# Turning x by VectorE block transposes and transfers instead of TensorE, and tokens of the gated layer in another order

## The chip, the cores and the metric

The kernel runs on one core of a Trainium2 chip. The metric is the device time of one execution in microseconds (us), as the median of several runs. One execution is profiled as well; its trace has a start and a duration for each instruction of the five engines (PE is TensorE, with PEld its weight loads, DVE is VectorE, ACT is ScalarE, POOL is GpSimd, SP is SyncE, which only issues transfers here) and for each transfer.

## The reference

Three layers follow each other over 3072 tokens (4 batches of 768) of 384 channels (8 heads of 48), all in float32:

```
for t in range(S):                                   # linear attention, per batch and head
    y[t] = r[t] @ (state + outer(u * k[t], v[t]))
    state = w[t][:, None] * state + outer(k[t], v[t])
x = attn_out as (3072, 384)
xn = x / sqrt(mean(x * x) + 1e-6) * rms_g            # gated layer
x1 = (silu(xn @ w_gate) * (xn @ w_val)) @ w_out      # d_ff 1536
r = relu(x1 @ w_in); out = (s * r * r + b) @ w_out2  # squared layer, d_ff 2048
```

## The kernel before

The tokens are taken in NSB = 6 stages of T = 512, each of two blocks of TB = 256, each block of C = 2 chunks of P = 128. Stage s of the attention runs beside the gated layer of stage s - 1: every engine's program goes through GROUPS = 36 numbered steps k, and in step k it first does its part of one group of the gated layer (`gated(s - 1, k)`) and then its part of the attention (`attention(s, k)`). The groups (`gate_group`) are gate 0, value 0, gate 1, value 1, out 0, gate 2, value 2, out 1 and so on up to out 11; a gate or value group is 9 matmuls of 128x512 (three tiles of channels k, KT = 3, each as three products of high and low parts, since every float32 operand is split in two fp32r parts `_hi` and `_lo`), and an out group 9 too. Stage 0 of the attention has nothing beside it. After stage 5 comes one gated layer alone, and then the squared layer (`squared_phase`).

The attention of a stage ends so. In step 24 TensorE does `attend(s, 0)` and in step 26 `attend(s, 1)` for the two blocks; VectorE adds the own-token part (`attention_out`, L921, into `y_sb[n]`, tokens on partitions, 384 channels along the row), ScalarE squares and sums (`square`), GpSimd makes the inverse root (`inverse_root`), VectorE multiplies (`normalise`, L945; block 0 in step 26, block 1 in step 28, behind `gated`).

The gated layer wants x with channels on partitions. In step TURN_AT = 29 TensorE transposes y (`turn_x`, L548): for each of the three tiles k and four chunks one 128x128 transpose into PSUM (`level_ps`, `mix_ps`), with channel 3i + k of y on partition i (`y_sb` read with a stride of three words). ScalarE copies the three results times the gain to `x_raw` (`x_out`, L720, semaphore `xe_done`). In step 33, when the last value group no longer reads x, ScalarE rounds `x_raw` to `x_hi` (`upper_x`, L726), and in step NEXT_AT = 34 VectorE makes `x_lo = x_raw - x_hi` (`lower_x`, L959). TensorE's first gate group of the next gated layer waits for `x_lo` tile by tile. Stage 0 does it without `x_raw`: `first_x` (L713) and `first_lower_x` (L952) read PSUM directly.

All transfers of the later stages are issued by SP, in a fixed order, each behind its own wait: for each stage the stores of an earlier gated layer's result (`store`, x1 to DRAM, three of 256 KB), natural k and r (`load_natural`), next keys, queries, values and decays. An SP wait that isn't met holds everything behind it. The last three of a stage are `load_queries(s + 1, 1)`, `load_values(s + 1, 1)` and `load_natural(2s + 2)`. The first stage loads `R` of both blocks, the unit matrix `eye` (rows of 512 bytes) and the `masks` (rows of 160 bytes) on ScalarE's own queue.

Other users of what the change touches: TensorE's `level` and `turn_keys` wait for `xe_done` before they overwrite PSUM that `x_out` reads; GpSimd's `own_values` overwrites `y_sb` and waits for `xt_done` (the transposes of TensorE); `x1_out_of_psum` (L769, ScalarE) copies the gated layer's output.

## Time and profile before

| | |
|---|---|
| time, median of 3 runs | 1022.48 us (1021.54 to 1025.43) |
| the profiled execution's own time | 1021.45 us |
| its span in the trace | 1019.3 us |
| TensorE busy | 996.5 us, 98% |
| VectorE, ScalarE, GpSimd busy | 523.2, 331.4, 266.2 us |
| data moved | 66.12 MB, mean 65 GB/s |

Matmuls are pipelined: one of 512 columns shows 0.39 us, but the next starts 0.23 us later, so what an instruction takes of TensorE is read from the starts of its neighbours. A stage takes some 97 us, the gated layer alone 73 us, the squared layer 66 us for each 512 tokens. The busy shares are averages; which transfer or engine matters in a stage is read from the timeline of that stage.

### The profile page before, as it was taken

How to read it: one execution, taken by the hardware profiler on the slowest of the kernel's cores; microseconds unless marked ns; L12 is line 12 of the kernel's file. 1: busy time of each engine (PE TensorE's matmuls, PEld its weight loads, DVE VectorE, ACT ScalarE, POOL GpSimd, SP SyncE). 2: the span in 40 equal slices, each digit the busy share in tenths (PEclk: the TensorE clock that was granted, in tenths of full speed). 3: DMA queues.
4: the chain of work that ended last, by engine and by line, in shares of the span. 5: the costliest groups of instructions: out<-in, count | busy, mean ns of one | idle time of the engine just before them, and what ended most of it. 6: DMA issues, size and time to landing. Idle time of an engine off the chain costs nothing.

```text
span 1019.3 us, 24567 instructions
## 1 busy us (share of the span) xinstructions
PE 996.5 (98%) x10614; PEld 863.9 (85%) x10614; DVE 523.2 (51%) x702; ACT 331.4 (33%) x565; POOL 266.2 (26%) x189
## 2 busy tenths in 40 slices
PE   5899999999999999999999999999999999999998
PEld 5778888888888888888888888898998989989898
DVE  6889836763776477547742225506327054161340
ACT  1442332233223312231323445505226043151340
POOL 4555723551454156316710550000000000000000
PEclk9999999999999999999999999999999999999999
DMA  7570240114013301420104311001010010100000
GB/s 265 163 285 10 83 161 32 49 46 158 33 48 96 138 5 48 147 88 3 49 3 176 103 32 63 0 24 39 17 46 0 23 39 8 54 0 15 15 8 23
DMA packets 21978, 66.12 MB, mean 65 GB/s; under 512 B 2944, under 2 KB 6272, under 8 KB 20608
## 3 DMA queue, kind: packets, MB, share of 16 engines
q1 hardware_dynamic: 21312, 63.65, 17.8%
q8 instruction: 73, 1.20, 0.5%
q10 hardware_dynamic: 576, 1.13, 0.3%
q14 instruction: 17, 0.14, 0.0%
HBM read 55.34 MB, written 9.44 MB: 64 GB/s over the span
## 4 chain that ended last, share of the span: by engine, by line
PE 87%; DVE 1%; issue 0%; ACT 0%; DVEq 0%
PE o_ps L1319 15%; PE o_ps L570 14%; PE value_ps L558 13%; PE gate_ps L558 13%; PE level_ps L47 10%; PE mix_ps L1319 5%; PE gate_ps L47 5%; PE value_ps L47 5%; PE level_ps L430 4%; PE level_ps L504 2%; PE mix_ps L504 2%; PE level_ps L482 1%; PE level_ps L548 0%; PE level_ps L446 0%; PE level_ps L466 0%; PE mix_ps L466 0%
## 5 line engine op out<-in xcount | busy, mean ns | idle before, releaser
L1393 DVE SCALAR_TENSOR_TENSOR sqr<-relu,sb_col 128x512 f32<-128x512 f32 x96 | 72.3, 753 | 216.9 <-ACT relu L1351 216.9
L1108 POOL TENSOR_TENSOR R<-R,arena 128x512 f32<-128x512 f32 x72 | 115.6, 1622 | 196.6 <-PE level_ps L430 175.8
L979 DVE TENSOR_TENSOR u_raw<-value_ps,u_raw 128x512 f32<-128x512 f32 x66 | 45.5, 690 | 126.2 <-PE value_ps L558 126.2
L751 ACT ACTIVATE u_raw<-gate_ps 128x512 f32<-128x512 f32 x72 | 43.0, 598 | 183.4 <-PE gate_ps L558 183.4
L1319 PE MATMUL o_ps<-wt_hi,g_lo 128*128 128x384 f32 x288 | 96.2, 334 | 0.0
L1319 PE MATMUL o_ps<-wt_hi,g_hi 128*128 128x384 f32 x288 | 96.2, 334 | 0.0
L1319 PE MATMUL o_ps<-wt_lo,g_hi 128*128 128x384 f32 x288 | 96.2, 334 | 0.0
L758 ACT ACTIVATE u_hi<-u_raw 128x512 fp32r<-128x512 f32 x66 | 41.7, 632 | 145.6 <-DVE u_raw L979 145.6
L570 PE MATMUL o_ps<-u_hi,wo_hi 128*128 128x512 f32 x216 | 88.4, 409 | 0.0
L558 PE MATMUL value_ps<-x_hi,w_hi 128*128 128x512 f32 x216 | 85.5, 396 | 0.0
L558 PE MATMUL gate_ps<-x_hi,w_hi 128*128 128x512 f32 x216 | 84.7, 392 | 0.7 <-DVE x_lo L952 0.7
L570 PE MATMUL o_ps<-u_hi,wo_lo 128*128 128x512 f32 x216 | 84.5, 391 | 0.0
L570 PE MATMUL o_ps<-u_lo,wo_hi 128*128 128x512 f32 x216 | 84.4, 391 | 0.0
L558 PE MATMUL value_ps<-x_lo,w_hi 128*128 128x512 f32 x216 | 84.1, 390 | 0.0
L558 PE MATMUL value_ps<-x_hi,w_lo 128*128 128x512 f32 x216 | 84.1, 389 | 0.0
L558 PE MATMUL gate_ps<-x_hi,w_lo 128*128 128x512 f32 x216 | 84.1, 389 | 0.0
L558 PE MATMUL gate_ps<-x_lo,w_hi 128*128 128x512 f32 x216 | 84.1, 389 | 0.0
L867 DVE TENSOR_TENSOR K<-K,arena 128x512 f32<-128x512 f32 x72 | 71.5, 1005 | 22.4 <-PE level_ps L430 20.8
L987 DVE TENSOR_TENSOR u_lo<-u_raw,u_hi 128x512 fp32r<-128x512 f32 x66 | 71.0, 1075 | 15.5 <-ACT u_hi L758 15.2
L430 PEld LDWEIGHTS level_ps<-R,K 64*64 64x64 f32 (+1 forms) x3584 | 55.7, 138 | 21.0 <-issue 10.4
L1398 DVE SCALAR_TENSOR_TENSOR g_lo<-sqr,sb_col,g_hi 128x512 fp32r<-128x512 f32 x96 | 71.6, 746 | 0.8
L430 PE MATMUL level_ps<-R,K 64*64 64x32 f32 (+1 forms) x3584 | 59.4, 222 | 11.6 <-DMA R<-rT 6.5
(166 smaller groups left out, 2132.0 us busy)
## 6 DMA issues: line engine op xcount, KB each, us to landing
kr_nat<-kr SPq DMA_DIRECT2D x10, 1152.0 KB, 6.5
K<-kT SPq DMA_DIRECT2D x12, 512.0 KB, 3.9
arena<-wT SPq DMA_DIRECT2D x12, 512.0 KB, 6.7
R<-rT SPq DMA_DIRECT2D x10, 512.0 KB, 4.0
w_raw<-wgv SPq DMA_DIRECT2D x12, 384.0 KB, 6.2
v_sb<-v SPq DMA_DIRECT2D x12, 384.0 KB, 5.2
x_scratch<-x_sb SPq DMA_DIRECT2D x18, 256.0 KB, 2.3
x_raw<-x_scratch SPq DMA_DIRECT2D x6, 768.0 KB, 4.3
```

Of the source, the lines that this page charges most:

```text
L47: mm = pe.matmul(ps, w[:, cols], x[:, k], start=(k == 0 and w is win_hi and x is x_hi), stop=(k == KT - 1 and w is win_lo))
L430: mm = pe.matmul(pairs_ps(s, blk)[i * SUB:i * SUB + keys, h * Q + q, blk * HALF:(blk + 1) * HALF], K[blk][rows, first_key:first_key + keys ...
L558: mm = pe.matmul(ps[:], w[:, f, j, k], x[:, k], start=(k == 0 and w is w_hi and x is x_hi), stop=(k == KT - 1 and w is w_lo))
L570: mm = pe.matmul(o_ps[j][:], w[:, f, j * P:(j + 1) * P], x[:, f % 2], start=(f == 0 and w is wo_hi and x is u_hi), stop=(f == F1 - 1 and w ...
L751: act.activation(u[:, f % 2], gate_ps[:], ACT.Silu).then_inc(silu_done, 1)
L867: dve.tensor_tensor(k, k, decay(blk, l, 1), ALU.mult).then_inc(kmul_done, 1)
L979: dve.tensor_tensor(u[:, f % 2], value_ps[:], u[:, f % 2], ALU.mult).then_inc(u_done, 1)
L987: dve.tensor_tensor(u_lo[:, f % 2], u[:, f % 2], u_hi[:, f % 2].bitcast(F32), ALU.subtract).then_inc(ulo_done, 1)
L1108: pool.tensor_tensor(q, q, decay(blk, l, 0), ALU.mult).then_inc(rmul_done, 1)
L1319: mm = pe.matmul(o_ps[t][:, 0:DM], g[:, f, t * P:(t + 1) * P], w[:, f], start=(f == 0 and g is g_hi and w is wt[0]), stop=(f == F2 - 1 and ...
L1393: dve.scalar_tensor_tensor(out=sq[f % 2][:], in0=relu[f % 2][:], scalar=sb_col[:, 0:1], in1=relu[f % 2][:], op0=ALU.mult, op1=ALU.mult).th ...
L1398: dve.scalar_tensor_tensor(out=g_lo[:, f], in0=sq[f % 2][:], scalar=sb_col[:, 1:2], in1=g_hi[:, f].bitcast(F32), op0=ALU.add, op1=ALU.subt ...
```

## The change

In stages 1 to 5 TensorE no longer turns x. VectorE transposes each chunk of y in blocks of 32 by 32 (`turn`, two instructions for a block of two chunks, straight behind `normalise` and, for block 0, behind the attention_out of block 1). Each 32x32 block is then right in itself but lies on the partitions of its tokens' group of 32 instead of its channels'. So SP stores the block of tokens to a DRAM scratch (`store_turned`, 3 transfers, semaphore `y_stored`) and loads it back with groups of 32 partitions exchanged (`load_turned`, 4 transfers, one for each quarter of the partitions, semaphore `x_in`), all in contiguous pieces of 64 words, 256 bytes. `x_raw` is the place of both. The gain is now multiplied in `upper_x` and again in `lower_x`, which becomes a scalar_tensor_tensor. The copy `x_out` and the semaphore `xe_done` go. Channels lie on partitions in their plain order (k * 128 + i), and the gate and value weights are laid out for that on the host. The tokens of a stage stand in another order in x (group of 32 within the chunk first, then chunk); stage 0, which stays on TensorE, writes its transposes into that order, and `x1_out_of_psum` restores the plain order.

```diff
 X1_BUFS = 3
+QUAD = P // 32
...
 TOP_AT = 18
-TURN_AT, NEXT_AT = 29, 34
+UPPER_AT, NEXT_AT = 33, 34
...
     return 2 * (blk + 1) if s == 0 else 2 * (s + 2)
+def by_quadrant(ap, n):
+    return ap.rearrange("p (a n j) -> p a n j", a=QUAD, j=32)[:, :, n]
+def of_block(ap, blk):
+    return ap.rearrange("p (a b f) -> p a b f", a=QUAD, b=2)[:, :, blk]
...
     return KT * (s + 1) + k + 1
-def attention_and_gated_phase(nc, block, a, whole, first, x1_dram, x1_out, x_hi, x_lo, const_in_squared, level_ps, mix_ps, gate_ps,
+def attention_and_gated_phase(nc, block, a, whole, first, x1_dram, y_dram, x1_out, x_hi, x_lo, const_in_squared, level_ps, mix_ps, gate_ps,
...
         return (first_y_ps if s == 0 else y_ps)[n]
-    def turned_ps(s, k, blk=1):
-        return o_ps[k] if s == 0 and blk == 0 else tail_ps[k]
+    def turned_ps(k, blk):
+        return o_ps[k] if blk == 0 else tail_ps[k]
...
     gate_done, value_done, out_done = sem("gate_done"), sem("value_done"), sem("out_done")
-    near_done, far_done, kt_out, sq_done, xe_done = (
-        sem("near_done"), sem("far_done"), sem("kt_out"), sem("sq_done"), sem("xe_done"))
+    near_done, far_done, kt_out, sq_done = sem("near_done"), sem("far_done"), sem("kt_out"), sem("sq_done")
+    y_turned, y_stored, x_in = sem("y_turned"), [sem(f"y_stored{i}") for i in range(2)], [sem(f"x_in{i}") for i in range(2)]
...
         wait(eng, st_done, turned(n))
+    def turned_quadrants(blk):
+        return x_raw[:].rearrange("p k (q b f) -> p k q b f", q=QUAD, b=2)[:, :, :, blk]
...
             sp.dma_start(v_sb[blk][:], a["v"][2 * s + blk]).then_inc(v_in[blk], 16)
+        def store_turned(s, blk):
+            wait(sp, y_turned, CH * (s - 1) + C * blk + C)
+            wait(sp, x_in[blk], QUAD * (s - 1) * 16)
+            for k in range(KT):
+                sp.dma_start(y_dram[blk, k], turned_quadrants(blk)[:, k]).then_inc(y_stored[blk], 16)
+        def load_turned(s, blk):
+            wait(sp, y_stored[blk], KT * s * 16)
+            for q in range(QUAD):
+                sp.dma_start(turned_quadrants(blk)[32 * q:32 * q + 32].rearrange("p k q f -> p (k q) f"),
+                             y_dram[blk, :, :, q].rearrange("k (a i) f -> i (k a) f", a=QUAD)).then_inc(x_in[blk], 16)
...
                     load_decay(s + 1, blk)
+            store_turned(s, 0)
+            load_turned(s, 0)
+            store_turned(s, 1)
+            if s + 1 < NSB:
                 load_queries(s + 1, 1)
+            load_turned(s, 1)
+            if s + 1 < NSB:
...
             if s > 0 and l == 1:
-                wait(pe, xe_done, KT * (s - 1))
...
             if n == 0:
-                wait(pe, xe_done, KT * (s - 1))
+                wait(pe, yo_done, CH * s)
...
                     mm.then_inc(y_done, 1)
-        def turn_x(s, chunks):
-            wait(pe, norm_done, CH * s + chunks[-1] + 1)
-            if s == 0:
-                wait(pe, far_done, copied(0, 1))
+        def first_turn(chunks):
+            wait(pe, norm_done, chunks[-1] + 1)
+            wait(pe, far_done, copied(0, 1))
...
                 for n in chunks:
-                    y = y_sb[n][:].rearrange("p (i k) -> p k i", k=KT)
-                    mm = pe.transpose(turned_ps(s, k, n // C)[:, n * P:(n + 1) * P], y[:, k], eye[:])
+                    mm = pe.transpose(by_quadrant(turned_ps(k, n // C), n), y_sb[n][:, k * P:(k + 1) * P], eye[:])
...
                 attend(s, 1)
-            if k == TURN_AT:
-                turn_x(s, range(CH))
...
             keep_busy(4, gate_ps)
-            turn_x(0, range(0, C))
-            turn_x(0, range(C, CH))
+            first_turn(range(0, C))
+            first_turn(range(C, CH))
...
             for k in range(KT):
-                cols = slice(blk * TB, (blk + 1) * TB)
-                act.activation(x_hi[:, k, cols], turned_ps(0, k, blk)[:, cols], ACT.Copy,
+                act.activation(of_block(x_hi[:, k], blk), of_block(turned_ps(k, blk), blk), ACT.Copy,
                                scale=g_col[:, k:k + 1]).then_inc(xhi_done, 1)
-        def x_out(s):
-            wait(act, xt_done, s + 2)
-            wait(act, xlo_done, KT * (s + 1))
-            for k in range(KT):
-                act.activation(x_raw[:, k], turned_ps(s, k), ACT.Copy, scale=g_col[:, k:k + 1]).then_inc(xe_done, 1)
...
             wait(act, value_done, F1 * s)
+            for blk in range(2):
+                wait(act, x_in[blk], QUAD * s * 16)
             for k in range(KT):
-                wait(act, xe_done, KT * (s - 1) + k + 1)
-                act.activation(x_hi[:, k], x_raw[:, k], ACT.Copy).then_inc(xhi_done, 1)
+                act.activation(x_hi[:, k], x_raw[:, k], ACT.Copy, scale=g_col[:, k:k + 1]).then_inc(xhi_done, 1)
...
                 wait(act, x1_out[j], g * 16)
-                act.activation(x1_sb[j][:], o_ps[j][:], ACT.Copy).then_inc(x1_done, 1)
+                act.activation(x1_sb[j][:].rearrange("p (n a j) -> p n a j", a=QUAD, j=32),
+                               o_ps[j].rearrange("p (a n j) -> p n a j", a=QUAD, j=32), ACT.Copy).then_inc(x1_done, 1)
...
                 square(s, 3)
-            if k == TURN_AT:
-                x_out(s)
-            if k == 33:
+            if k == UPPER_AT:
...
             for k in range(KT):
-                cols = slice(blk * TB, (blk + 1) * TB)
                 wait(dve, xhi_done, KT * blk + k + 1)
-                dve.scalar_tensor_tensor(out=x_lo[:, k, cols], in0=turned_ps(0, k, blk)[:, cols], scalar=g_col[:, k:k + 1],
-                                         in1=x_hi[:, k, cols].bitcast(F32), op0=ALU.mult,
-                                         op1=ALU.subtract).then_inc(xlo_done, 1)
+                dve.scalar_tensor_tensor(out=of_block(x_lo[:, k], blk), in0=of_block(turned_ps(k, blk), blk),
+                                         scalar=g_col[:, k:k + 1], in1=of_block(x_hi[:, k], blk).bitcast(F32),
+                                         op0=ALU.mult, op1=ALU.subtract).then_inc(xlo_done, 1)
...
                 wait(dve, xhi_done, split_tiles(s, k))
+                dve.scalar_tensor_tensor(out=x_lo[:, k], in0=x_raw[:, k], scalar=g_col[:, k:k + 1],
+                                         in1=x_hi[:, k].bitcast(F32), op0=ALU.mult, op1=ALU.subtract).then_inc(xlo_done, 1)
+        def lower_squared_x():
+            for k in range(KT):
+                wait(dve, xhi_done, split_tiles(NSB, k))
                 dve.tensor_tensor(x_lo[:, k], x_raw[:, k], x_hi[:, k].bitcast(F32), ALU.subtract).then_inc(xlo_done, 1)
+        def turn(s, blk):
+            wait(dve, norm_done, CH * s + C * blk + C)
+            wait(dve, xlo_done, split_tiles(s - 1, KT - 1))
+            for c in range(C):
+                out = turned_quadrants(blk).rearrange("p k q (c j) -> p (k q) c j", c=C)[:, :, c]
+                dve.transpose(out, y_sb[C * blk + c][:].rearrange("p (b j) -> p b j", j=32)).then_inc(y_turned, 1)
...
                 attention_out(s, 3)
+                turn(s, 0)
...
                 normalise(s, 1)
+                turn(s, 1)
...
                     attention(s, k)
-        lower_x(NSB)
+        lower_squared_x()
...
                 n = C * blk + c
-                wait(pool, xt_done, s + 1 if s > 0 else 0)
+                if s == 1:
+                    pool.wait_ge(xt_done, blk + 1)
+                else:
+                    wait(pool, y_turned, CH * (s - 2) + n + 1)
...
     x1_dram = nc.dram_tensor("x1_scratch", (NSB, P, KT, T), F32).ap()
+    y_dram = nc.dram_tensor("y_scratch", (2, KT, P, QUAD, C * 32), F32).ap()
...
     x = {k: np.asarray(v) for k, v in x.items()}
-    gate, val = (x[n].reshape(P, KT, F1, P).transpose(2, 0, 1, 3) for n in ("moe_w_gate", "moe_w_val"))
+    gate, val = (x[n].reshape(KT, P, F1, P).transpose(2, 1, 0, 3) for n in ("moe_w_gate", "moe_w_val"))
...
         "u": np.ascontiguousarray(x["u"].reshape(DM)),
-        "g": np.ascontiguousarray(x["moe_rms_g"].reshape(P, KT)),
+        "g": np.ascontiguousarray(x["moe_rms_g"].reshape(KT, P).T),
```

## Rows read from the trace of the kernel before

**Rows 1.** The page: busy time of each engine; TensorE's clock in 40 slices.

```profile
PE 996.5 (98%) x10614; PEld 863.9 (85%) x10614; DVE 523.2 (51%) x702; ACT 331.4 (33%) x565; POOL 266.2 (26%) x189
...
PEclk9999999999999999999999999999999999999999
```

**Rows 2.** Waits of TensorE: total, times, longest, in us; the one of the first x_lo.

```profile
PE gate_ps L558 <- DVE x_lo L952: 0.7, 1, 0.7
```

**Rows 3.** Timeline of TensorE around the turning in stage 1: start, us, instruction.

```profile
143.95 0.40 PE L558 MATMUL gate_ps<-x_hi,w_lo 128*128 128x512 f32 x1
144.18 1.07 PE L548 MATMUL level_ps<-eye,y 128*128 128x128 f32 x8
...
145.46 0.48 PE L558 MATMUL value_ps<-x_hi,w_hi 128*128 128x512 f32 x1
145.78 0.40 PE L558 MATMUL value_ps<-x_lo,w_hi 128*128 128x512 f32 x1
```

**Rows 4.** TensorE's transposes of y after stage 0: durations in ns, first and last start.

```profile
L548 PE MATMUL level_ps<-eye,y x40: 270/277/282, 144.2 to 534.0; 128*128 128x128 f32 x40
...
L548 PE MATMUL mix_ps<-eye,y x20: 277/277/277, 145.1 to 534.4; 128*128 128x128 f32 x20
```

**Rows 5.** Timeline of TensorE around the transposes of K in stage 2.

```profile
212.45 0.60 PE L466 MATMUL mix_ps<-eye,K 128*128 128x128 f32 x4
...
213.68 0.48 PE L558 MATMUL value_ps<-x_hi,w_hi 128*128 128x512 f32 x1
```

**Rows 6.** Timeline of VectorE, end of stage 2 (idle before, and its releaser, in brackets).

```profile
236.05 0.55 DVE L921 TENSOR_TENSOR y<-mix_ps,y 128x384 f32<-128x384 f32 x1
237.81 0.69 DVE L979 TENSOR_TENSOR u_raw<-value_ps,u_raw 128x512 f32<-128x512 f32 x1 [1.21 <-PE value_ps L558]
...
239.87 0.74 DVE L945 TENSOR_SCALAR y<-y,roots 128x384 f32<-128x384 f32 x2
...
253.23 1.90 DVE L959 TENSOR_TENSOR x_lo<-x_raw,x_hi 128x512 fp32r<-128x512 f32 x3
```

**Rows 7.** TensorE in the chain that ended last: the two out groups that end stage 2.

```profile
251.40 4.17 PE o_ps L570 x18
```

**Rows 8.** Timeline of SP's queue, end of stage 2 and start of 3: issues.

```profile
236.53 0.43 SPq L331 DMA_DIRECT2D kr_nat<-kr  x1
256.23 1.33 SPq L341 DMA_DIRECT2D x_scratch<-x_sb  x3
```

**Rows 9.** Transfers: stretches 256:260, 625:631, 6:7, 7:8 us; issues, KB, us to landing.

```profile
DMA  0000000000389999999999999989999500000000
GB/s 0 0 0 0 0 0 0 0 0 0 123 328 348 389 328 471 410 348 348 348 369 471 389 369 348 389 328 471 369 369 369 185 0 0 0 0 0 0 0 0
...
DMA  0000000991269499989979543000000000000000
...
q10 hardware_dynamic: 110, 0.04, 14.0%
...
q10 hardware_dynamic: 105, 0.04, 14.9%
...
kr_nat<-kr SPq DMA_DIRECT2D x10, 1152.0 KB, 6.5
...
x_scratch<-x_sb SPq DMA_DIRECT2D x18, 256.0 KB, 2.3
```

**Rows 10.** Groups by line and shape: busy us, mean ns of one, idle before.

```profile
L1398 DVE SCALAR_TENSOR_TENSOR g_lo<-sqr,sb_col,g_hi 128x512 fp32r<-128x512 f32 x96 | 71.6, 746 | 0.8
...
L905 DVE COPY_PREDICATED near<-masks,alpha 128x512 f32<-128x512 uint8 x10 | 22.6, 2264 | 0.0
...
L666 ACT ACTIVATE near<-level_ps 32x1024 f32<-32x1024 f32 x10 | 10.2, 1016 | 0.1
...
L945 DVE TENSOR_SCALAR y<-y,roots 128x384 f32<-128x384 f32 x24 | 9.0, 416 | 6.1 <-POOL roots L1144 6.1
...
L726 ACT ACTIVATE x_hi<-x_raw 128x512 fp32r<-128x512 f32 x15 | 8.3, 616 | 0.0
```

More of the change, by code:

```diff
@@ L1430, in build @@
         with nc.Block() as block:
-            kept = attention_and_gated_phase(nc, block, a, whole, first, x1_dram, x1_out, x_hi, x_lo, const_in, level_ps,
+            kept = attention_and_gated_phase(nc, block, a, whole, first, x1_dram, y_dram, x1_out, x_hi, x_lo, const_in, level_ps,
                                              bank["mix_ps"], bank["gate_ps"], bank["value_ps"], o01_ps, o_ps)
```

## The prediction

> **What bounds the kernel now.** I read the page first, for each engine's busy time and TensorE's granted clock: TensorE is busy 996.5 of 1019.3 us, VectorE, ScalarE and GpSimd are about half busy or less, and the clock is full in all 40 slices [rows 1]. The waits of TensorE, longest first, say when it is not fed: all of them lie before the first gated layer; the last is the 0.7 us for the first x_lo, and nothing is waited for after it [rows 2]. The chain that ended last is TensorE's own queue all the way. So from about 60 us on, every 0.1 us taken from TensorE's queue ends the kernel 0.1 us sooner, and other engines, SP's queue and transfers matter only from where they are late for TensorE. The reader is to see in the timeline of the turning what it costs in the queue, and in the timelines of VectorE, ScalarE and SP how much time lies between the last y and the first x_lo of the next gated layer.
>
> **Removed: 12 transposes of TensorE in each of stages 1 to 5.** A matmul's own duration (0.39 us) is pipelined, so I go by starts. Two neighbouring matmuls of the gated layer start 0.23 us apart (143.95 to 144.18, where the transposes begin). The transposes start at 144.18, the next value matmul at 145.46 and the one behind it at 145.78 [rows 3]. That is 1.60 us for 12 transposes and one matmul, so 1.60 - 0.23 = 1.37 us for the transposes and the change back. The 60 transposes lie in five such groups [rows 4] of the same form: 5 x 1.37 = 6.85 us. ScalarE's three copies out of PSUM go too; they were beside the path.
>
> **Stage 0 stays on TensorE**, with contiguous reads of y instead of every third word, and PSUM written and read in pieces. The transposes of K, contiguous, take 213.68 - 212.45 = 1.23 us for 12, against 1.28 with the stride [rows 5]: 0.02 us in each group of 6. The six copies to x_hi and six to x_lo now go in runs of 64 words, and the copies of the layer's output (ScalarE) in runs of 32. ScalarE's copy into near writes runs of 32 words at 1.0 ns a word (1016 ns for 1024) [rows 10], as cheaply as plain ones. I take 0; from a gain of 0.3 us to a loss of 0.6 us (0.1 us more for each of six copies in a row) in all.
>
> **Added on VectorE: 4 block transposes of 128x384 a stage.** No row has one. Bounds: 0.42 us, the tensor_scalar of the same shape, and 1.7 us, the rate of the slowest form in this kernel (2264 ns for 512 words) on 384 [rows 10]. I take 0.55 us, near the first, as the shape and the memory are the same: 1.1 us for a block of two. VectorE has holes there: between the last attention_out (236.6) and the next product over 1 us, and over 4 us behind the normalisation that ends at 240.6 (0.74 us from 239.87) [rows 6]. u_lo of value 9 is wanted by out 9, two groups of the gated layer (over 4 us) later, so at 0.55 or at 1.7 us TensorE doesn't wait for it. The transposes lie beside the path, 0 us.
>
> The Trainium skill ("VectorE: DVE Perf Modes", The three transpose paths) has 311 ns for 128x128 in bf16; by that three of them, 0.93 us, would be an estimate for one transpose here, the chain below 0.8 us later and the sum the same.
>
> **Added on SP and the DMA engines: 3 stores and 4 loads for each block of a stage.** This is the disputed part, since x must be back before the next gated layer. All in the clock of stage 2, since the five stages repeat it: the last attention_out ends at 236.60, the next layer's first matmul starts at 251.40 + 4.17 = 255.57 [rows 6, 7], which the removal makes 254.2. In front of it stand upper_x on ScalarE (0.62 us for one tile, L726) and lower_x on VectorE, which becomes a scalar_tensor_tensor of 0.75 us (as L1398), and their signals: 1.5 us [rows 10]. So x_in of block 1 may come at 252.7. (The second and third tile follow at 0.7 us each, as fast as TensorE takes them.)
>
> Prices of a transfer: a store's first packet moves 0.8 us after its issue (257.0 against 256.23) and a load's 1.0 us (626.05 against 625.07); completion comes 0.3 us behind a store's last byte and 0.6 us behind a load's; issues are 0.44 us apart [rows 8, 9]. The new ones are cut in pieces of 256 bytes: 3 x 512 = 1536 a store of a block, 96 for each of 16 engines, and 4 x 384 = 1536 again, 96 each, for its load. The nearest rows for such pieces are those of ScalarE's queue (q10) in the opening (the unit matrix in rows of 512 bytes, the masks in rows of 160): 14.0% of 16 us over 110 packets is 20 ns each, and 14.9% over 105 is 23 ns [rows 9]. I take 21.5 ns for 256 bytes, 2.06 us for 96. The upper end is the packet of 2048 bytes in the stores of x1, 2.15 us over 24 for each engine, 90 ns.
>
> The queue then runs so. turn of block 0 follows attention_out(3) in VectorE's order, so although normalise of block 0 was done before it, its signal comes at 236.6 + 1.1 = 237.7. Store 0: 0.8 to its first packet, 2.06 of packets, 0.3 to completion, 240.86; SP waits for it, nothing passes. Load 0: 1.0 and 2.06, its packets are through at 243.92. Store 1 was issued meanwhile (y_turned of block 1 comes at 240.6 + 1.1 = 241.7, SP has issued load 0 by 242.6), and its packets follow on: 2.06 and 0.3, 246.28. R of the next stage, 512 KB at some 400 GB/s [rows 9], is issued behind store 1 and keeps the engines 1.3 us, which covers the 1.0 of load 1: 1.3, 2.06, 0.6, in all 250.24. The four hand-overs between engines, some 0.1 us each as between x_raw's users now, make it 250.6. That is 2.1 us inside the 252.7. So **the round trip is hidden, by little**: 0 us. Four lots of 96 packets are in series, so each further 1 ns a packet costs 0.38 us of the margin: it is used up at 21.5 + 5.5 = 27 ns. At the 90 ns of the long packets the trip would be 26 us longer.
>
> What is moved behind SP's new waits: R, v of block 1 and kr of the next stage, issued before up to 236.53 [rows 8]: R now from 244 on, v and kr behind load 1, from 248 on. kr lands 6.5 us after its issue [rows 9], by 256, and R, which is less than half of it, well by 251. GpSimd multiplies R for level 1 of the next stage, and TensorE wants that only behind the fourth group of the next layer, 4 x 2.05 us past 254.2, at 262; kr is for GpSimd's work behind that same group. v is for step 15. The stores of x1 come at 256.23, after all of this [rows 8]. Nothing of it reaches TensorE, 0 us; the wait of TensorE for x_raw's old reader falls away, which was never the last.
>
> **Sum.** 1021.45 (the profiled execution, span 1019.3) - 6.85 = 1014.6. The median of three is 1022.48, 1.0 above that execution, so a median should be near 1015.6. I say 1015.2.
>
> **Rivals.**
> A. The round trip is a little late, from 27 ns a piece on. For it: the margin is 2.1 us, two SP waits in series, and one block's load sits in front of the other's store. Against it: q10's row is at 20 to 23 ns for pieces longer on average. TensorE would stand at the first matmul of each next layer, for x_lo. With stores alone at twice the row (43 ns; no row shows a small store into DRAM) the chain is 2 x 2.06 = 4.1 us longer, 2.0 us a stage past the margin, 10 us in all: 1025.
> The Trainium skill ("DMA: Bandwidth & Descriptors", Specifications) states that a transfer needs 512 bytes for line rate, and that below it the DMA engine does read-modify-write. The pieces here are below it; what that would do is case A, and no row here has such a store.
> B. Slower outright: both ways cost twice the row, 43 ns. The chain is 8.2 us longer, 6.1 us a stage past the margin, 31 us: 1045. It decides against the change from 1.4 us of waiting a stage (6.85 / 5), 31 ns a piece. Against it is the same row, by a factor of 1.4.
> C. The transposes on VectorE take the 1.7 us of the bound: the turn of block 0 ends at 240.0, then come product, lower and norm (2.8 us with ScalarE between), the turn of block 1 ends at 246.2, and the trip at 246.2 + 0.8 + 2.06 + 0.3 + 1.3 + 2.06 + 0.6 = 253.3: 0.6 us late a stage, 3 us, 1018.
> D. The saving doesn't come because the transposes lay in time that TensorE had anyway. Starts apart by 0.107 us a transpose and no wait behind them [rows 2, 3] speak against it; it would be 1022.
>
> **Chances.** Forecast 0.56; A 0.20 (anything from 1017 to 1028, mostly within 0.5%); B 0.15; C 0.06; D 0.03. The measurement can tell 0.5%, 5.1 us, from no change: faster is below 1017.4, slower above 1027.6. Faster 0.58 (the forecast and what lies below 1017.4 of C), same 0.25 (A, D and most of C), slower 0.17 (B and the end of A). The forecast's own range is 1013.5 to 1017; with A and C the range is 1013.2 to 1028, which leaves B and the noise below out.
>
> **What would show it.** No transposes of level_ps and mix_ps from y after 60 us, and value matmul 10 right behind gate 10, 0.23 us on. TensorE's waits: none for x_lo of lower_x in the five stages; each that is there is A or B, and its length times five the loss. The duration of VectorE's transposes settles C. The time from an issue of y_scratch to its landing, some 3 us for stores and loads of 384 KB, and the packets' busy time settle the price of 256 bytes. The prediction is wrong if x_hi in a stage starts later than u_hi's last half ends, by over 1.5 us.

## The result, and the profile after

The changed kernel takes 1020.06 us in the median of 20 runs (1017.31 to 1024.81), against 1022.48 us before (20 runs, 1020.8 to 1025.43): a ratio of 0.9977, 95% interval 0.9967 to 0.9988. So the change makes the kernel faster, but only by 2.4 us, where 7.3 were forecast. By the line of 0.5% that the prediction drew, this counts as no change, to which it gave a chance of 0.25. The profiled execution took 1020.0 us itself, with a span of 1017.9 (before: 1021.45 and 1019.3).

The page first. TensorE lost 60 matmuls and 5.7 us of busy time against [rows 1], VectorE gained 13 us, the clock is full in every slice as before, and there are far more short packets (2944 under 512 bytes before):

```profile
PE 990.8 (97%) x10554; PEld 856.6 (84%) x10554; DVE 536.4 (53%) x722; ACT 324.0 (32%) x550; POOL 266.5 (26%) x189
...
PEclk9999999999999999999999999999999999999999
...
DMA packets 53819, 73.99 MB, mean 73 GB/s; under 512 B 34784, under 2 KB 38112, under 8 KB 52448
```

TensorE's timeline at the place where it turned x, here in stage 2, which answers to [rows 3]: value 10 follows gate 10 at the 0.23 us of any two neighbours. The removal is there.

```profile
241.63 0.39 PE L588 MATMUL gate_ps<-x_hi,w_lo 128*128 128x512 f32 x1
241.86 0.39 PE L588 MATMUL value_ps<-x_hi,w_hi 128*128 128x512 f32 x1
```

TensorE's waits between 68 and 620 us, where the gated layers of stages 0 to 5 run. Before, this view had only the two issue waits of level_ps (1.0 us) and the one for state. Now there are three for the last operand of a layer, `u_lo` of value 11, one for the x_lo of the next layer, and 0.7 us more of "issue" (time in which no signal is seen that TensorE waits for):

```profile
PE o_ps L600 <- DVE u_lo L1025: 2.2, 3, 1.0
PE level_ps L536 <- issue: 1.0, 2, 0.6
PE mix_ps L536 <- issue: 0.7, 2, 0.5
PE gate_ps L588 <- DVE x_lo L979: 0.6, 1, 0.6
PE mix_ps L536 <- DVE state L961: 0.6, 1, 0.6
```

SP's queue at the end of stage 2, to be held against [rows 8]. R of the next stage was issued at 235.57 before; it now goes at 246.41, and the last load of x at 248.13:

```profile
237.75 1.92 SPq L357 DMA_DIRECT2D y_scratch<-x_raw  x3
241.40 1.87 SPq L362 DMA_DIRECT2D x_raw<-y_scratch  x4
243.37 3.00 SPq L357 DMA_DIRECT2D y_scratch<-x_raw  x3
246.41 0.65 SPq L340 DMA_DIRECT2D R<-rT  x1
248.13 1.84 SPq L362 DMA_DIRECT2D x_raw<-y_scratch  x4
250.07 0.53 SPq L351 DMA_DIRECT2D v_sb<-v  x1
250.64 0.43 SPq L346 DMA_DIRECT2D kr_nat<-kr  x1
```

VectorE in the same place, answering to [rows 6]. The transposes take 1.03 us for two, in holes as forecast. But the two halves of u_lo take 2.01 us; each alone is 0.42:

```profile
236.69 1.03 DVE L992 STREAM_TRANSPOSE x_raw<-y 128x384 f32<-128x384 f32 x2
...
240.82 1.04 DVE L992 STREAM_TRANSPOSE x_raw<-y 128x384 f32<-128x384 f32 x2
...
251.19 2.01 DVE L1025 TENSOR_TENSOR u_lo<-u_raw,u_hi 128x256 fp32r<-128x256 f32 x2 [0.21 <-ACT u_hi L785]
254.20 2.08 DVE L979 SCALAR_TENSOR_TENSOR x_lo<-x_raw,g_col,x_hi 128x512 fp32r<-128x512 f32 x3 [1.00 <-ACT x_hi L748]
```

GpSimd's timeline gives the reason. Its multiplication of R for block 1, which before followed the first at once (two from 240.78 on, 3.00 us), now waits for the late R and starts 0.12 us ahead of u_lo. R lands at 250.95, 0.12 us before the multiplication starts, though the view writes "issue" for this wait; in stages 1, 3 and 4 it starts 0.12 us behind R's landing as well, but in stage 1 it is over just before u_lo begins:

```profile
240.95 1.53 POOL L1143 TENSOR_TENSOR R<-R,arena 128x512 f32<-128x512 f32 x1 [2.44 <-DVE y L966]
251.07 1.51 POOL L1143 TENSOR_TENSOR R<-R,arena 128x512 f32<-128x512 f32 x1 [8.59 <-issue]
```

ScalarE's timeline: x_hi, whose input the forecast had back at 250.6, is released by the load only at 253.44, after ScalarE has stood idle for 1.97 us:

```profile
253.44 1.95 ACT L748 ACTIVATE x_hi<-x_raw,g_col 128x512 fp32r<-128x512 f32 x3 [1.97 <-DMA x_raw<-y_scratch]
```

And two stretches of 1 us in which the DMA engines have little but pieces of 256 bytes (the last two columns are their busy share and GB/s):

```profile
239.00:240.00 1.00, 1.00 (x6) 0.84 (x5) 0.57 (x1) 0.40 (x1) 0.00 (x0) 1.00 0.96 200
240.00:241.00 1.00, 1.00 (x6) 0.81 (x6) 0.97 (x4) 0.00 (x0) 0.05 (x1) 1.00 0.90 186
```

**Where the time went.** TensorE's queue is still the whole path, so I cut the profiled execution by starts of its matmuls: the first one of gated layer 0, the last gated group before the squared layer, and, for each of stages 1 to 5, two places. "Layer end" is from the first matmul of out 10 to the first of the next layer's gate 0 (two out groups, 4.16 us when nothing waits). "Step 24" is the small matmuls of `update` and `attend(s, 0)`. The squared layer is 398.9 us in all kernels, and some 2.1 us lie outside the span. All such cuts are of one profiled execution for each kernel; executions of one kernel differ by up to 7.5 us, so a difference of a microsecond in a cut needs a second trace or a pattern over the stages.

| us | before | after |
|---|---|---|
| start of gated layer 0 | 59.57 | 59.99 |
| gated layers, in all | 560.87 | 558.99 |
| layer end, stages 1 to 5 | 4.15, 4.17, 4.16, 4.17, 4.17 | 4.95, 5.41, 5.37, 4.57, 4.17 |
| step 24, stages 1 to 5 | 5.71, 4.52, 4.26, 4.31, 3.85 | 5.81, 4.65, 4.26, 4.93, 4.36 |

560.87 - 6.85 (the transposes, as forecast) + 3.65 (layer ends) + 1.36 (step 24) = 559.03, and 558.99 is measured. So in these two executions the forecast's saving is all there, and two losses take back 5.0 us of it, neither of which had a term in the forecast's sum. The start of layer 0 is no part of it: it lies between 59.6 and 62.2 us in kernels with the same opening code.

### The profile page after: what moved, and what is told of

It reads as the page before. It is cut to its first block, busy times and chain, and to the rows that moved or that the text cites. A ratio compares the mean times of both kernels' runs of the same rounds, so it can differ in the third digit from the quotient of the medians.

```text
span 1017.9 us, 24528 instructions
## 1 busy us (share of the span) xinstructions
PE 990.8 (97%) x10554; PEld 856.6 (84%) x10554; DVE 536.4 (53%) x722; ACT 324.0 (32%) x550; POOL 266.5 (26%) x189
## 4 chain that ended last, share of the span: by engine, by line
PE 84%; DVE 2%; DMA 1%; SPq 1%; issue 0%; ACT 0%; DVEq 0%; ACTq 0%
PE o_ps L1357 15%; PE o_ps L600 12%; PE gate_ps L588 12%; PE value_ps L588 12%; PE level_ps L47 10%; PE mix_ps L1357 5%; PE gate_ps L47 5%; PE value_ps L47 5%; PE level_ps L462 4%; PE level_ps L536 2%; PE mix_ps L536 2%; PE level_ps L514 1%; DVE u_lo L1025 1%; DMA x_raw<-y_scratch 0%; DMA y_scratch<-x_raw 0%; PE level_ps L478 0%
## 5 line engine op out<-in xcount | busy, mean ns | idle before, releaser
L462 PE MATMUL level_ps<-R,K 64*64 64x32 f32 (+1 forms) x3584 | 59.6, 222 | 12.2 <-DMA R<-rT 6.7
```

What stands on the lines that cost most here:

```text
L462: mm = pe.matmul(pairs_ps(s, blk)[i * SUB:i * SUB + keys, h * Q + q, blk * HALF:(blk + 1) * HALF], K[blk][rows, first_key:first_key + keys ...
```

## Theories

Theory T: the layer ends are late because of the transfers. It has two parts. T1, the round trip through the scratch brings x too late (rival A of the prediction). T2, R is issued behind the first trip, so GpSimd's multiplication moves onto u_lo. Rivals: the pieces of 256 bytes or VectorE's transposes are themselves what costs, whatever the order (T0), or the loss lies in TensorE's own stream (S), which is what the step 24 row suggests for its 1.4 us.

## Experiments

All but e5 were timed in 5 rounds beside the kernel before. Diffs are against the changed kernel, unless they say otherwise.

**e1, R first.**

```diff
+            if s + 1 < NSB:
+                load_queries(s + 1, 1)
             store_turned(s, 0)
             load_turned(s, 0)
             store_turned(s, 1)
-            if s + 1 < NSB:
-                load_queries(s + 1, 1)
             load_turned(s, 1)
```

> The changed kernel with the load of R of block 1 issued ahead of the first store of the turned y, where it stood before the change; nothing else. My theory: the change lost 3.65 us of its 6.85 at the ends of stages 1 to 4 (the stretch from out 10 to the next layer's first matmul is 4.95, 5.41, 5.37 and 4.57 us there against 4.17), because R behind two waits of SP comes late, so GpSimd's multiplication of it moves from 242 to 251 us and lies on VectorE's u_lo of the last value group (1.6 us in place of 0.42), and because R's packets lengthen the round trip by 1.3 us. Then with R first the four stretches are 4.2 us, GpSimd's multiplication of block 1 starts right behind that of block 0, and the median is 1016.4 us, 6 us below the kernel before (ratio 0.994). Rival: the round trip is too long by itself (seven issues, two DRAM passes): x_hi still starts after the u_hi halves by over 1.5 us, the stretches stay above 4.6 us, and the median stays near 1019 to 1020 (0.997).

Measured: 1017.08 us, ratio 0.9936 (0.9921 to 0.9952), below the change's own interval. Layer ends 4.14, 4.15, 4.17, 4.75, 4.17: late by 0.58 in all, not 3.65. TensorE's waits, same stretch:

```profile
PE level_ps L536 <- issue: 1.5, 2, 0.9
PE mix_ps L536 <- issue: 1.0, 2, 0.8
PE mix_ps L536 <- DVE state L961: 0.5, 1, 0.5
PE gate_ps L588 <- DVE x_lo L979: 0.4, 1, 0.4
```

The waits for u_lo are gone, and 0.4 us for one x_lo is what the bare round trip costs. The trip still has the same pieces, so what is left for T0 is 0.58 us at most. The place of one issue in SP's queue carried 3.07 of the 3.65 us. Step 24 got worse by 0.84 (24.85 in all against 24.01), though no instruction of TensorE was changed: 560.87 - 6.85 + 0.58 + 2.20 = 556.80, and 556.85 is measured.

**e2, only the collision taken away.** R stays late; GpSimd multiplies its block 1 after u_lo.

```diff
-                multiply_queries(s + 1, 0)
+                multiply_queries(s + 1, 0, [0])
+                wait(pool, ulo_done, F1 * s)
+                multiply_queries(s + 1, 0, [1])
```

> The changed kernel; only GpSimd's multiplication of R of block 1 for the next stage waits until the last u_lo of the running gated layer is written, all transfers stay where they are. If the collision of GpSimd and VectorE is what stretches u_lo (my theory), both halves of u_lo take 0.76 us together again in stages 2, 3 and 4, and what remains in them is the lateness of x_in alone: stretches of some 4.9, 5.0, 4.7 and 4.4 us, a median of 1019 (about 1 us below the changed kernel's 1020.06). If the stretched u_lo has another cause (transfers writing the memory), it stays at 1.2 to 2.0 us and the median at 1020.

Measured: 1018.58 us, 0.9953 (0.9936 to 0.9970). Layer ends 4.81, 4.35, 5.05, 4.43, 4.16, late by 1.99. VectorE's u_lo, first all of them (ns, shortest, median and longest), then those of stage 2 in the timeline:

```profile
L1025 DVE TENSOR_TENSOR u_lo<-u_raw,u_hi x12: 418/423/427, 153.6 to 614.9; 128x256 fp32r<-128x256 f32 x12
```

```profile
250.64 0.76 DVE L1025 TENSOR_TENSOR u_lo<-u_raw,u_hi 128x256 fp32r<-128x256 f32 x2 [0.21 <-ACT u_hi L785]
```

In the changed kernel the same group reads as follows:

```profile
L1025 DVE TENSOR_TENSOR u_lo<-u_raw,u_hi x12: 411/423/1677, 154.0 to 616.3; 128x256 fp32r<-128x256 f32 x12
```

TensorE waits for no u_lo, but twice for x_lo:

```profile
PE gate_ps L588 <- DVE x_lo L979: 1.2, 2, 0.7
```

By the layer ends of these two traces the collision is then 3.65 - 1.99 = 1.66 us (the medians are 1.5 us apart), and the late R costs the trip itself some 1.4 more (1.99 against e1's 0.58): its packets and its issue stand in front of the last load. The two overlap, since a stage that has waited for u_lo has less to wait for x_lo.

**e3, no round trip.** Neither store nor load of the scratch. This leaves out the exchange of partition groups in stages 1 to 5; ScalarE takes x_raw straight from the transposes.

```diff
-            store_turned(s, 0)
-            load_turned(s, 0)
-            store_turned(s, 1)
             if s + 1 < NSB:
                 load_queries(s + 1, 1)
-            load_turned(s, 1)
-            if s + 1 < NSB:
                 load_values(s + 1, 1)
...
-            for blk in range(2):
-                wait(act, x_in[blk], QUAD * s * 16)
+            wait(act, y_turned, CH * s)
```

> The changed kernel without the stores to and loads from the scratch (left out: the exchange of the groups of partitions, so x is not in the right place in stages 1 to 5); x_hi waits for VectorE's transposes alone and the order of SP's other loads is that of before. It gives the worth of the 60 transposes taken from TensorE when nothing is late. My sum: 1022.48 - 6.85 = 1015.6 us, ratio 0.9933. Rival: part of the saving is lost elsewhere (in stage 0's strided PSUM access, in VectorE's added 11 us, in instruction fetches seen as issue waits in steps 24 to 26), then it is 1017 to 1018.

Measured: 1016.54 us, 0.9939 (0.9922 to 0.9957); all layer ends 4.16; gated layers 555.57 = 560.87 - 6.85 + 1.56 (step 24), within 0.01. So VectorE's transposes hide wholly, and what transfers can cost here is the layer ends. A loss in step 24 stays with no round trip in the kernel: it isn't the trip's.

**e4, turn block 0 earlier; R between the two trips.**

```diff
                 normalise(s, 0)
+                turn(s, 0)
                 attention_out(s, 2)
                 attention_out(s, 3)
-                turn(s, 0)
...
             load_turned(s, 0)
+            if s + 1 < NSB:
+                load_queries(s + 1, 1)
             store_turned(s, 1)
-            if s + 1 < NSB:
-                load_queries(s + 1, 1)
             load_turned(s, 1)
```

> The changed kernel with two moves: VectorE turns block 0 right behind its normalise, ahead of the attention_out of block 1 (some 5 us earlier), and SP's order is store 0, load 0, R of block 1, store 1, load 1. Block 0's trip is then over before block 1's begins. My theory: x_in of block 1 comes at about 250.5 in the clock of stage 2 (now 253.4), nothing is late, the five stretches are 4.17 us, and the median equals that of the kernel without the trip, 1015.6 (0.9933). Rival: block 1's own trip (store, load, two latencies) is what is too long; then x_hi still starts at 252 or later and the stretches stay over 4.4 us.

Measured: 1015.57 us, 0.9926 (0.9910 to 0.9941), the lowest median of all. Layer ends late by 0.49, about as e1, so with R out of the way turning earlier adds little in the trace. All of the 0.49 us lies in stage 3, where none was expected.

**e5, the same kernel with 64 waits ahead of TensorE's first attention**, all on a semaphore level that is met long before, to move the rest of TensorE's program to another place in its stream.

```diff
+        for _ in range(64):
+            pe.wait_ge(k_in[0], 16)
         first_attention()
```

> The kernel with the early turn, with 64 waits that are met put ahead of all of TensorE's work (nothing else; they cost some time in the opening). In every kernel with the transposes taken out, the stretches of step 24 (update 2, 3 and attend 0) of stages 1 to 5 take 24.0 to 24.9 us together, against 22.65 in the kernel before, mostly stages 4 and 5 (4.9 to 5.5 and 4.4 to 4.7 against 4.31 and 3.85), with waits that the trace calls issue. Theory: it hangs on where TensorE's dense small instructions fall in its stream of fetched instructions, not on the data; then shifting the stream by 64 moves the holes: at least two of the five stretches change by 0.3 us or more, in either direction, while stage 3's 4.27 may stay. Rival: it is a data or semaphore wait of the change (GpSimd's y, VectorE later); then the five stretches repeat those of the early turn (5.75, 4.38, 4.27, 5.16, 4.72) within 0.15.

Measured, one run: 1016.91 us. The start of layer 0 moved from 60.53 to 63.61, and the gated layers shrank from 556.58 to 552.28. Step 24 is 4.93, 3.85, 4.27, 4.31, 3.84: 21.20 in all, where e4 has 24.28 and the kernel before 22.65. Nothing of the work was changed, so the step 24 loss is no work of the change: theory S for that part, and T for the other. But the place in the stream alone doesn't fix it. The changed kernel, e1, e2, e3, e4 and e7 below have the same instructions of TensorE in the same places, and their step 24 takes 24.0, 24.8, 24.3, 24.2, 24.3 and 22.9 us.

**e6, the collision put into the kernel before** (diff against that one).

```diff
-                multiply_queries(s + 1, 0)
+                multiply_queries(s + 1, 0, [0])
+                wait(pool, last_u_done, s)
+                multiply_queries(s + 1, 0, [1])
```

> The kernel before, with one wait more: GpSimd's multiplication of R of block 1 for the next stage is held until the first half of the last product of the running layer is done, so that it runs at the time of VectorE's last u_lo. No transfer and no transpose is changed. Theory (collision of the two engines alone): u_lo takes 1.5 to 2.0 us for its two halves in stages 1 to 4 in place of 0.76, TensorE waits for it before out 11, the stretch from out 10 to the next layer is 5.0 to 5.4 us in place of 4.16, and the kernel is 3.5 to 5 us slower, ratio 1.0035 to 1.005. Rival: the stretched u_lo came from the transfers then in flight or from x_raw being written; then u_lo stays at 0.76 and the time at 1.000.

Measured: 1025.44 us, 1.0029 (1.0017 to 1.0040), less than the 3.5 us or more that were expected in the median. Layer ends 5.11, 5.12, 5.12, 5.12, 4.17: 0.95 us in each of the four stages that load a next R, with not one transfer changed. TensorE's wait, and the u_lo of that kernel:

```profile
PE o_ps L570 <- DVE u_lo L992: 2.8, 4, 0.7
```

```profile
L992 DVE TENSOR_TENSOR u_lo<-u_raw,u_hi x12: 412/421/1354, 157.5 to 624.2; 128x256 fp32r<-128x256 f32 x12
```

The timelines of GpSimd and VectorE at the end of its stage 2:

```profile
255.45 1.54 POOL L1108 TENSOR_TENSOR R<-R,arena 128x512 f32<-128x512 f32 x1 [9.64 <-DVE u_raw L982]
```

```profile
255.91 1.69 DVE L992 TENSOR_TENSOR u_lo<-u_raw,u_hi 128x256 fp32r<-128x256 f32 x2 [0.21 <-ACT u_hi L763]
```

GpSimd's instruction ends at 256.99; the first half of u_lo, 1.35 us long from 255.91, at 257.27. In the changed kernel the ends are 252.58 and 252.87. Both times VectorE finishes 0.3 us after GpSimd, however early it began, and GpSimd is not slowed (1.51 and 1.54 us; 1.53 for the one that runs alone at 240.95). The traces of the changed kernel, e6, e9 and e12 (the last two below) have fifteen such meetings, with u_lo starting 0.05 to 1.0 us into GpSimd's instruction and lasting 0.8 to 1.7 us, and in all fifteen it ends 0.28 us after GpSimd's. So the u_lo that starts second stands until GpSimd's instruction is over. The kernel before has such meetings too, 26 of them with the u_lo of 512 columns of the earlier groups, where TensorE has time; each of these ends 0.54 to 0.55 us after GpSimd's. All 66 of them (shortest, median and longest in ns), and one that starts 0.1 us into a GpSimd instruction of 1.84 us:

```profile
L987 DVE TENSOR_TENSOR u_lo<-u_raw,u_hi x66: 672/693/2290, 66.7 to 611.8; 128x512 fp32r<-128x512 f32 x66
...
179.11 2.29 DVE L987 TENSOR_TENSOR u_lo<-u_raw,u_hi 128x512 fp32r<-128x512 f32 x1
```

The Trainium skill ("SBUF — State Buffer", Who interferes with whom) states a rule for this: a VectorE instruction with two inputs in SBUF contends with a GpSimd instruction that reads SBUF, for a pair of ports that they share as an exclusive lock, and the order of issue decides which of the two is blocked. These traces agree: u_lo and the multiplication of R are such a pair, and the longest u_lo falls from 1677 to 427 ns when the pair is parted (e2).

**e7, e4 with store 0 ahead of the decays.**

```diff
+            store_turned(s, 0)
             if s + 1 < NSB:
                 for blk in range(2):
                     load_decay(s + 1, blk)
-            store_turned(s, 0)
```

> The kernel with the early turn, and SP issues the store of block 0's turned y ahead of the two loads of the decays (1 MB) instead of behind them. With the early turn the store phase of block 0 takes 4.6 us without those loads (stage 5) and 5.6 to 6.4 with them ahead (stages 1 to 4); in stage 3 the chain then ends 0.5 us late. Theory: store 0 to load 0 returns to 3.7 us, x_hi waits for no transfer in any stage, median 1015.1. Rival: the decays then delay load 0 or GpSimd's first multiplication by as much, and the median stays at 1015.6 or rises.

Measured: 1016.12 us, 0.9932 (0.9915 to 0.9949), 1.0 above what was expected. All layer ends are 4.14 to 4.16 and TensorE's waits are down to these:

```profile
PE mix_ps L537 <- DVE state L962: 0.6, 1, 0.6
PE level_ps L537 <- issue: 0.4, 1, 0.4
PE mix_ps L537 <- issue: 0.4, 2, 0.2
```

SP's queue shows how: store 0 goes at 232.18 (237.75 in the changed kernel), 14 us ahead of the last load's issue, and R is out of the way at 239.32.

```profile
232.18 1.92 SPq L357 DMA_DIRECT2D y_scratch<-x_raw  x3
234.15 2.02 SPq L336 DMA_DIRECT2D arena<-wT  x2
236.88 2.39 SPq L362 DMA_DIRECT2D x_raw<-y_scratch  x4
239.32 0.47 SPq L340 DMA_DIRECT2D R<-rT  x1
241.26 1.92 SPq L357 DMA_DIRECT2D y_scratch<-x_raw  x3
246.50 1.84 SPq L362 DMA_DIRECT2D x_raw<-y_scratch  x4
```

With gated layers of 553.98 us its trace is the best of those with no added instructions. Its time can't be told from those of e1, e3 and e4: the four intervals overlap.

**e8 to e12, the place in TensorE's stream.** 64 semaphore increments on TensorE, which do nothing else, ahead of `first_attention` in e7 (e8), in the changed kernel (e9) and in the kernel before (e10); the same 64 spread in the opening, 32, 24 and 8, where TensorE was thought to wait anyway, in e7 (e11) and in the changed kernel (e12). Here e8 to e10, then the spread form:

```diff
+        for _ in range(64):
+            pe.sem_inc(shifted, 1)
         first_attention()
```

```diff
+        def move_stream(n):
+            for _ in range(n):
+                pe.sem_inc(shifted, 1)
...
+                if (l, blk) == FIRST_ORDER[1]:
+                    move_stream(32)
...
             keep_busy(4, gate_ps)
+            move_stream(24)
             first_turn(range(0, C))
             first_turn(range(C, CH))
             keep_busy(3, gate_ps)
+            move_stream(8)
```

> The kernel with the early turn and the early store of block 0, with 64 increments of an unused semaphore ahead of TensorE's work, where it waits for its first keys and queries anyway; they move everything behind them in its stream of instructions. In the look with 64 waits the five stretches of step 24 took 21.20 us together (4.93, 3.85, 4.27, 4.31, 3.84) against 22.92 without. Theory (the place in the stream decides the issue holes): the same 21.2 us here, and the median is 1.3 to 1.7 us below 1016.1, so 1014.6, ratio 0.992. Rival: the look was one lucky execution; then it stays at 1015.6 to 1016.1.

> The changed kernel itself with the same 64 increments. If 1.4 us of the saving was lost in step 24 by where TensorE's instructions fall, the stretches of stages 4 and 5 return to 4.31 and 3.85 (now 4.93 and 4.36), the rest (late R and the round trip, 3.65 us) stays, and the median is 1018.6 to 1019.0. If not, 1020.1.

> The kernel before with the same 64 increments: what the place in the stream is worth by itself. Its stretches of step 24 are 5.71, 4.52, 4.26, 4.31, 3.85. Each of its stages has 24 instructions of TensorE more than the changed one, so the same shift falls on other instructions. Theory: the sum of 22.65 moves by 0.5 us or more, with holes of issue in other stages, and the median by as much, in either direction. Rival: the sum stays within 0.3 us and the median at 1022.5.

> The kernel with the early turn and the early store, with the 64 increments spread: 32 ahead of the second level of the opening, where TensorE waits 2.4 us, 24 ahead of the first transposes of y (1.6 us of waiting), 8 ahead of the first gated layer (0.7 us). All 64 in one place put the first matmul 4.15 us later (10.72 against 6.57), and that outweighed what step 24 gained. Theory: the increments lie in waits that are there anyway, the five stretches of step 24 take 21.2 us as with the 64 together (22.9 without), and the median is 1014.4 to 1015.0, 1.3 us below 1016.1. Rival: they cost as much as they bring, 1016 and up.

> The changed kernel with the same spread increments. Theory: step 24 takes 21.2 us in place of 24.0, the stage ends stay late by 3.6 to 5 us in all, and the median is 1018.0 to 1018.8 in place of 1020.1. With the holes gone the 6.85 us of the transposes, less the late stage ends, must account for the whole difference to the kernel before. Rival: 1020 or more.

| | median, us | ratio (95%) | start of layer 0 | gated layers | step 24, sum |
|---|---|---|---|---|---|
| e7 | 1016.12 | 0.9932 (0.9915 to 0.9949) | 61.45 | 553.98 | 22.92 |
| e8, e7 moved | 1019.17 | 0.9966 (0.9954 to 0.9977) | 66.70 | 552.61 | 21.19 |
| e11, e7 moved, spread | 1017.80 | 0.9952 (0.9938 to 0.9966) | 63.78 | 552.64 | 21.21 |
| after | 1020.06 | 0.9977 (0.9967 to 0.9988) | 59.99 | 558.99 | 24.01 |
| e9, after moved | 1022.40 | 0.9994 (0.9982 to 1.0007) | 65.15 | 556.97 | 21.18 |
| e12, after moved, spread | 1022.46 | 0.9996 (0.9986 to 1.0006) | 65.82 | 556.42 | 21.18 |
| before | 1022.48 | | 59.57 | 560.87 | 22.65 |
| e10, before moved | 1027.44 | 1.0050 (1.0035 to 1.0064) | 65.89 | 561.37 | 21.18 |

In every kernel that is moved step 24 falls to about 21.2 us, in e10 too. So the step 24 loss of the change, 1.36 us, is not work, and the kernel before has 1.47 us of the same kind. But e10 has a new hole 1.7 us long elsewhere: step 26 of stage 3 takes 5.23 us instead of 3.24, and 560.87 - 1.47 + 1.99 = 561.39 accounts for its gated layers. Its median, expected to move with the step 24 sum, rose by 5.0 us instead, and its layer 0 starts 6.3 us later. TensorE's waits in e8 between 68 and 620 us, then the new one of e10 in that view and in the timeline:

```profile
PE mix_ps L538 <- DVE state L965: 0.6, 1, 0.6
```

```profile
PE level_ps L505 <- issue: 1.7, 1, 1.7
...
339.91 0.25 PE L505 MATMUL level_ps<-state,R 64*64 64x48 f32 x1 [1.68 <-issue]
```

What these holes wait for can be read from the traces' transfers. Queue q8, which the page calls "instruction", moves 73 packets of 16384 bytes in each kernel, about one every 10 us while the gated layers run; in the changed kernel its row (packets, MB, share of the 16 engines) is

```profile
q8 instruction: 73, 1.20, 0.5%
```

In the fourteen traces TensorE has 28 issue holes of 0.2 us or more between 68 and 620 us, and each of them ends 1.27 to 1.59 us after one of these packets has landed. In e10 the packet takes from 337.62 to 338.61 us, and the hole ends at 339.91. The same hole differs with its packet: in stage 4 of the changed kernel the packet took 0.95 us and the hole is 0.37 us, in e1 1.45 and 0.92. So the traces point to TensorE standing there for its next instructions. That would depend both on where its program reaches such a load and on when the load comes and how long it takes, and so fits that step 24 moves with the 64 instructions and also between kernels with the same program of TensorE. It is not shown by a run, since none changed a load by itself.

Moving doesn't pay here, and the four medians for which a number was expected (e8, e9, e11, e12) came out 2.8 to 4.6 us above it. The 64 increments delay TensorE's first matmul, in e8 against e7, from 6.57 to 10.72 us, and the start of layer 0 by 5.2 us, more than the 1.4 us by which the gated layers shrink:

```profile
10.72 1.93 PE L464 MATMUL level_ps<-R,K 64*64 64x32 f32 x64 [10.72 <-issue]
```

```profile
6.57 1.93 PE L463 MATMUL level_ps<-R,K 64*64 64x32 f32 x64 [6.57 <-DMA R<-rT]
```

That is 65 ns each beyond what lies in TensorE's wait for R. They take longer than that: in e11 the 32 ahead of the second group, which in e7 had waited 2.42 us, make it 4.17 us, by which one takes some 130 ns (an estimate from 4.17 / 32), and they no longer fit into the wait:

```profile
12.70 1.94 PE L464 MATMUL level_ps<-R,K 64*64 64x32 f32 x64 [4.17 <-issue]
```

Spread out they cost the opening less in e11 (63.78 against 66.70) but not in e12 (65.82 against 65.15), and neither beats the kernel it comes from. The layer ends of e9 (5.08, 5.48, 5.22, 5.32, 4.14) and e12 (4.90, 4.78, 5.10, 5.39, 4.17) are late by 4.4 and 3.5 us, where the changed kernel has 3.65: they stay late when the holes of step 24 are gone, so the two losses are separate.

## Why the prediction was right and where it failed

The direction was right; the size was not: a ratio of 0.9977 stands for 2.4 us, a third of the 7.3 forecast, and what was to be the likeliest case's own range (1013.5 to 1017) didn't hold it.

- **Removal of the transposes, 6.85 us: right.** In each stage value 10 starts 0.23 us after gate 10, and the gated stretch adds up with the full 6.85.
- **Transposes on VectorE beside the path: right.** 552 ns in the median where 0.55 us was taken, and with e3 at 4.15 to 4.17 us for each layer end their cost is 0. Rival C is out.
- **Stage 0 at nothing:** the start of layer 0 is 0.42 us later, inside the 59.6 to 62.2 of equal openings; the traces can't say more.
- **The price of a 256-byte piece: right.** At a share of 0.90 and 186 GB/s, 16 engines move 256 bytes in 20 ns each of busy time (0.90 x 16 x 256 / 186); 21.5 was taken. Rivals A and B had their price from dearer pieces, and that price isn't there. These pieces run at half the rate of the long packets of [rows 9], 186 to 200 GB/s against some 400. The rule of the Trainium skill ("DMA: Bandwidth & Descriptors", Specifications) that a transfer below 512 bytes does not reach line rate agrees with this; whether the engines do read-modify-write no run here shows.
- **The trip's sum: mis-sized by 2.8 us.** x_in was to be there at 250.6 and x_hi started at 253.44, past the deadline of 252.7. Load 0 is issued 3.65 us after store 0, where 3.16 had been summed, load 1 comes 6.73 us after load 0, where 5.42 had been, and x_hi starts 5.31 us after load 1, where 4.3 had been. The first two hold SP's own issue time, which had no term: a store of 512 pieces takes 0.64 us of SP, not the 0.44 of the stores in [rows 8]; three take 1.9 and four loads 1.9, and in stage 2 the second three stores took 3.0, in stage 3 the first four loads, for a reason that stays open. The last load took 5.0 to 6.3 us from issue to x_hi with R, v and kr around it, and 4.0 in stage 5, which has none of them. By itself this costs 0.6 us in all five stages together (e1): rival A's mechanism with a small price.
- **"Nothing of it reaches TensorE, 0 us": the step that failed.** This was said of what is moved behind SP's new waits. R was judged by when TensorE wants its product, at 262; it landed at 250.95, by 251 as forecast, and TensorE doesn't wait for that product. But between R and TensorE stands GpSimd, whose multiplication started at 251.07 instead of some 242.3, on top of VectorE's last u_lo, which TensorE wants at once. That is 1.66 us (the changed kernel against e2; 0.95 a stage in e6), and what R's packets and issue do inside the trip is another 1.4. Together 3.07 us, all of which goes when R is issued first (e1). The trace of the kernel before could have warned of it: there a u_lo of 0.69 us takes up to 2.29 us beside GpSimd.
- **The sum had no term for TensorE's own stream.** Removing 12 matmuls a stage moves all that follows against the loads of instructions, and holes came in step 24 for 1.36 us more than before. Nothing in the profile before could have given this number, but the two "issue" waits that it does show in the steps 24 could have widened the range.
- **Rival D** (the saving doesn't come) is out by e3 and e7. Of what would show a step wrong, the prediction named the right sign: x_hi starting over 1.5 us after u_hi's last half ends. It ends at 251.47, and x_hi starts 1.97 later.

**Open.** Why some loads of instructions come early enough and others don't: a shift by 64 instructions removes the holes of step 24 in all six moved kernels and makes a new one in step 26 of e10. How much of the 1.36 us another execution of the same two kernels would show. Why one group of issues of SP takes 3.0 us in some stages and 1.9 in others. And whether e4 or e7 is the faster one.

## What to carry to other kernels

When a change moves a transfer, follow it through every engine that uses its data, and ask not only whether the product is still in time for the bottleneck but also what the engine in between now runs beside: an off-path instruction of 1.5 us on GpSimd stretched one of 0.4 us on VectorE to 1.7. Price a round trip by the issuing queue as well as by bytes and pieces, and keep transfers that others need soon out of it: here the place of one issue was worth 3.1 us in the layer ends, more than the 2.4 that the whole change gained. And when the bottleneck's program gets shorter, holes of 0.2 to 1.7 us can come and go in its dense stretches of small matmuls; before blaming data, compare such stretches stage by stage, and look in the queue of instruction loads for one that landed just before the hole ended.

## What the runs showed of the hardware

- A VectorE tensor_tensor of 128x256 with both inputs in SBUF, 423 ns in the median, takes up to 1677 ns when it starts during a GpSimd tensor_tensor of 1.5 us (1736 ns in e9), and ends 0.28 us after it in 15 of 15 cases; the form of 128x512, 693 ns in the median, takes up to 2290 ns and ends 0.54 to 0.55 us after it (26 cases in the kernel before); the GpSimd instruction is not slowed.
- Stores and loads in pieces of 256 bytes between SBUF and DRAM run at 186 to 200 GB/s over 16 engines, 20 ns of an engine for a piece; SP is busy 0.64 us with the issue of a store of 512 of them, 1.7 at the longest.
- The block transpose of 128x384 float32 words on VectorE takes 552 ns (535 to 579), near a tensor_scalar of that shape (416 ns).
- TensorE's dense small matmuls have holes of 0.2 to 1.7 us that the profile calls issue. All 28 of them between 68 and 620 us in fourteen traces end 1.27 to 1.59 us after a packet of 16384 bytes of the instruction queue q8 has landed. 64 semaphore increments ahead of TensorE's work put its first matmul 4.15 us later; one takes some 130 ns by 32 of them in e11.
